# The copies of the last three expert results go from VectorE to ScalarE

### Which function is being tuned?

```python
def _moe2_ref(x, w_gate, w_noise, noise, w1, w2):
    ...
    out = np.zeros((N, D), dtype=np.float32)
    for e in range(E):
        for k in range(2):
            mask = top2[:, k] == e
            ...
            h = np.maximum(x[mask] @ w1[e], 0.0)
            out[mask] += top2_w[mask, k, None] * (h @ w2[e])
    return out.astype(np.float32)
```

### What does the change do?

ScalarE gets a function `take_last` that waits for a tile's product and for the store before, and copies the result from PSUM to `y_sb`. It does so for tiles GL-2, GL-1 and GL, each just ahead of that tile's store. VectorE's three `take_y` calls for these tiles are gone. Nothing else is changed.

```diff
@@ ScalarE
+            def take_last(g):
+
+                act.wait_ge(y_ready, g + 1)
+                act.wait_ge(y_stored, 16 * g)
+                nc.scalar.copy(y_sb[:], ps[:, y_bank(g), :]).then_inc(y_taken, 1)
+
             hidden(GL)
             end_high(GL - 1, 0)
             hidden_high(GL)
             end_high(GL - 1, 1)
+            take_last(GL - 2)
             store_y(GL - 2)
+            take_last(GL - 1)
             store_y(GL - 1)
             act.wait_ge(wmix_ready, 2)
             for r in range(ABREAST):
                 act.wait_ge(lo_got[r], 16 * T // ABREAST)
             for t in range(2, T, 3):
                 nc.scalar.mul(y_lo[t][:], y_lo[t][:], wmix[:, t, 0:1]).then_inc(lo_scaled_scalar, 1)
+            take_last(GL)
             store_y(GL)
@@ VectorE
             end_low(0)
             hidden_low(GL)
-            take_y(GL - 2)
             end_low(1)
-            take_y(GL - 1)
 
             dve.wait_ge(wmix_ready, 2)
             ...
             for t in range(T):
                 if t % 3 < 2:
                     nc.vector.tensor_scalar(y_lo[t][:], y_lo[t][:], wmix[:, t, 0:1], None, ALU.mult).then_inc(lo_scaled, 1)
-            take_y(GL)
             for t in range(T):
```

### What does the profiler show before the change?

How to read it: one execution, slowest core, us unless ns; L and a number is a source line. 1 busy time by engine, 2 the same in 40 slices (tenths; PEclk the granted TensorE clock), 3 DMA queues, 4 the chain that set the end, 5 groups by cost and what they waited for, 6 DMA issues and landing times.

```text
span 982.7 us, 18531 instructions
## 1 busy us (share of the span) xinstructions
PE 948.0 (96%) x5834; PEld 840.7 (86%) x5835; DVE 530.2 (54%) x948; ACT 327.3 (33%) x457; POOL 493.6 (50%) x715
## 2 busy tenths in 40 slices
PE   6999999999999999999979999999999999999992
PEld 6999999999999999999768888888888888888881
DVE  5555555556556556573654655454544545545437
ACT  2532333243242243332313433334333343333421
POOL 5892000100200200498668898888877887603342
PEclk9999999999999999999989999999999999999997
DMA  8622243342352253554558677665675664447858
GB/s 318 250 98 76 55 129 86 91 147 76 92 157 76 79 136 98 182 191 163 155 182 179 181 179 182 178 171 147 176 182 158 165 171 92 97 91 176 196 150 300
DMA packets 200230, 147.55 MB, mean 150 GB/s; under 512 B 166256, under 2 KB 166384, under 8 KB 200176
## 3 DMA queue, kind: packets, MB, share of 16 engines
q1 hardware_dynamic: 181696, 91.51, 36.1%
q0 software_dynamic: 12288, 44.05, 14.2%
q10 hardware_dynamic: 6192, 11.27, 3.1%
HBM read 65.80 MB, written 40.63 MB: 108 GB/s over the span
## 4 chain that ended last, share of the span: by engine, by line
PE 94%; DVE 3%; issue 1%; DMA 1%; ACT 0%; SPq 0%; DVEq 0%; ACTq 0%
PE ps L1372 24%; PE ps L1487 23%; PE ps L1385 21%; PE ps L1399 14%; PE ps L1403 7%; PE ps L1413 1%; PE ps L1341 1%; PE ps L1320 1%; DVE y_lo L1307 1%; PE ps L1349 0%; DMA QKV<-qkv 0%; DMA xT_halves<-routed_x 0%; DVE xg_part L1013 0%; ACT xg_part L694 0%; DVE hT_part L1025 0%
## 5 line engine op out<-in xcount | busy, mean ns | idle before, releaser
L1372 PE MATMUL ps<-W,xg_part 128*128 (+1 forms) x1032 | 251.7, 399 | 5.9 <-DVE xg_part L1013 5.9
L1372 PEld LDWEIGHTS ps<-W,xg_part 128*128 128x128 f32 x1032 | 195.3, 190 | 53.9 <-issue 6.7
L1487 PE MATMUL ps<-W,hT_part 128*128 (+1 forms) x1008 | 241.4, 395 | 0.0
L1487 PEld LDWEIGHTS ps<-W,hT_part 128*128 128x128 f32 x1008 | 189.7, 188 | 44.2
L1385 PE MATMUL ps<-x_part,W 128*128 128x384 f32 x1152 | 221.7, 341 | 0.5 <-DVE x_part L885 0.5
L1385 PEld LDWEIGHTS ps<-x_part,W 128*128 128x128 f32 x1152 | 200.9, 188 | 2.7 <-issue 0.7
L575 POOL TENSOR_TENSOR W<-EXraw,W 128x256 fp32r<-128x256 f32 x224 | 182.8, 846 | 4.7
L538 POOL DMA_INDIRECT routed_x<-x_halves,slot_blk x30 | 29.6, 988 | 300.8 <-DVE slot_blk L968 292.3
L1399 PE MATMUL ps<-g_part,W 128*128 128x384 f32 x768 | 150.6, 338 | 0.0
L1399 PEld LDWEIGHTS ps<-g_part,W 128*128 128x128 f32 x768 | 134.8, 188 | 0.3 <-ACT g_part L666 0.2
L571 POOL TENSOR_SCALAR W<-EXraw 128x256 fp32r<-128x256 f32 x224 | 114.7, 538 | 27.7 <-PE ps L1487 12.4
(11 more groups left out here) (186 smaller groups left out, 735.3 us busy)
## 6 DMA issues: line engine op xcount, KB each, us to landing
EXraw<-in_w POOLq DMA_DIRECT2D x24, 1024.0 KB, 6.1
QKV<-qkv SPq DMA_DIRECT2D x15, 768.0 KB, 4.5
routed_y<-y_sb ACTq DMA_DIRECT2D x43, 256.0 KB, 2.1
routed_y<-zero_tile SPq DMA_DIRECT2D x14, 768.0 KB, 3.9
Wraw<-w_moe SPq DMA_DIRECT2D x16, 512.0 KB, 9.6
EXraw<-in_w SPq DMA_DIRECT2D x8, 1024.0 KB, 5.4
out<-y_lo SPq DMA_DIRECT2D x18, 256.0 KB, 4.1
routed_x<-zero_tile SPq DMA_DIRECT2D x8, 256.0 KB, 2.3
```

Of the source, the lines that this page charges most:

```text
L1372: last = nc.tensor.matmul(dst, a(ha), b(hb), start=(opens and i == 0), stop=(closes and i == n - 1))
L1487: last = nc.tensor.matmul(ps[:, y_bank(g), :], rows[hh][:, n, :], W[hw][:, weights(slot, W1W + n * DM, DM)], start=(n == 0 and k == 0), st ...
```

### What were the times without the change?

| what | value |
|---|---|
| median of three runs | 984.35 us |
| the profiled execution | 984.22 us, span 982.7 us |
| PE (TensorE) busy | 948.0 us, 96% |
| DVE (VectorE) busy | 530.2 us, 54% |
| ACT (ScalarE) busy | 327.3 us, 33% |
| POOL (GpSimd) busy | 493.6 us, 50% |
| the chain that ended last | PE 94%, DVE 3%, issue 1%, DMA 1% |

### What did the forecast say?

Stores of `out`, begun late behind VectorE's copy, were taken to set the end. A gain of 3.4 us, put between the DMA estimate's 1.7 and the chain's 4 to 5, gave 980.9 us, range 979.0 to 982.6.

### Did it help?

The edit hardly moved the run time (-0.23%).

| | median us | range |
|---|---|---|
| before (11 executions) | 984.2 | 982.8 to 987.31 |
| changed (11 executions) | 982.08 | 980.31 to 982.66 |

The ratio is 0.9977 with a 95% interval of 0.9968 to 0.9986, which is 2.3 us less, give or take 0.9. The profiled execution of the changed kernel took 980.74 us with a span of 979.1. In a later set of runs the gain came out smaller: 981.86 us against 982.76 before, ratio 0.9989 (0.9972 to 1.0007), which by itself can't be told from nothing.

What follows compares the result with a forecast made beforehand.

Steps and rivals of the forecast that it cites:

- What bound the end: End of the kernel: SyncE's stores of `out` set the span; without VectorE's three copies mixing can start 5.5 us earlier.
- when the last gathered rows are there: Last `y_hi` gather, issued at 965.84: the last mix can't start before about 971, 4 us gain at best.
- The estimate from the DMA engines: From 958.4 us to the end: 21.1 us of full work, not done before 979.5; so 981 against 982.7.
- the chain's 4 to 5: Mixing and gathers at the end: mixing starts 5.5 us earlier, the last mix 4 us at best; gain 4 to 5.
- The way to no gain: Early stores delay the late gathers; only the DMA engines' idle sixth before 964, about 1 us, is won: 983.4 us.

### Why was the prediction right, and which terms of it were off?

The prediction said 980.9 us, a gain of 3.4, within 979.0 to 982.6, and faster by over 0.2% with a chance of 0.82. The measured median is 982.08 us, against 984.2 before: a gain of 2.1 us between the medians, and 0.9977 (0.9968 to 0.9986) as a ratio. A second set of runs gave 0.9989 (0.9972 to 1.0007), so the direction is right, and that the gain is over 0.2% is not certain.

**What bound the end, and why the change helps: right.** The prediction held that the stores of `out` set the end, and that they began late only because VectorE's program had a copy of TensorE's last result ahead of the mixing. With the copies on ScalarE the mixing began 5.1 us before TensorE's end instead of 0.6 us after it, and the first store was issued 5.7 us earlier against that end, where 5.5 was predicted. The stores then ran out earlier: from TensorE's end to the end of the span it took 17.26 us, before 19.37. That 2.1 us is the gain (1.7 in a second profile, with 17.68). Neither part of the change gave a gain that could be measured: with ScalarE taking only the last tile the time was 1.0005 (0.999 to 1.0019) of before, and with it taking only the two tiles before that one it was 1.0001 (0.9992 to 1.0011).

**The step that was mis-sized: when the last gathered rows are there.** The prediction let the last gather of `y_hi` be issued 2.5 us after TensorE's end, as before, added 1 us for the issue and 4.1 us to the landing, and so put the earliest last mixing 7.6 us after TensorE's end. It began 12.7 us after it, even later than the 11.9 of before, since both terms were off:

- The issue came 3.1 us later, 5.6 us after TensorE's end. The twelve plain scalings now met other gathers: one took 3.27 us and the next 1.72, against at most 1.28 before, and the DMA engines were 57% busy in that stretch where they had been 87%. That the scalings did it is shown by the changed kernel with them in the two-input form, where no gather took over 1.27 us.
- The landing took 6.98 us, where 4.1 was the median before (the longest was 6.5). The time to landing is counted from the start of the issue, so the 1 us added for it was counted twice; it hid a third of this.

What the late issues cost is less than they look. With the scalings 0.54 us later no gather was held, the last mixing began 2.2 us earlier than in the changed kernel, and yet from TensorE's end to the span's end it took 17.54 us. By an estimate from kernels that issue their gathers on time and start the stores 1.1 or 7.7 us before TensorE's end, the changed kernel lost 0.4 to 0.8 us by them. A longer hold is dear: with each scaling just ahead of its mixing, one gather of 8.04 us made that last part 18.63 us, and in the two-input form, without a hold, it was 15.69. The kernels that did best had the gathers on time and started the stores another 3.4 to 4.7 us earlier: with the scaling done before the gathers begin, 979.09 us (0.9967 of before) and 15.07 us; with each scaling ahead of its mixing in the two-input form, and ScalarE's scalings first, 980.17 us (0.9969) and 15.56.

**The estimate from the DMA engines: near, in part by luck.** The prediction reckoned that from 958.4 us on, 4.9 us before TensorE's end, 21.1 us of full work were left for the DMA engines, which would allow a gain of 1.7 us, and hoped for more because gathers and stores overlap. Two things that it didn't count nearly cancelled. From the same place on, the DMA engines moved 343 GB/s over the 22.2 us that were left, where before it was 301 over 24.3. But in the 4 us ahead of it, with the gathers held, they had moved 195 GB/s and not 265, so about 0.3 MB more was left over. The 21.1 us were the work at the rate of before and not a bound. That the volume counts is shown all the same: with only every second block stored, the changed kernel's last part fell by 3.5 us to 13.8. The 3.4 us chosen lay between this estimate and the chain's 4 to 5 without a measured reason, and the measurement lies near the lower end.

**The way to no gain: it happened in part.** It was to come from stores that slow the gathers' transfers, down to a gain of 1 us. Transfers did become slower: the median landing was 5.1 us instead of 4.1, and the last took 6.98. They stayed slow where gathers were issued on time (7.17 and 7.42 us for the last in the two best kernels), and those kernels still gained most. So the slower transfers took part of the gain and not nearly all of it.

**What stays open.** Which gather is held, and which is let through in 1.0 to 1.3 us, was not explained. The kernel in which ScalarE scales first, and the same kernel with a pause of VectorE before its third mixing, run the same instructions up to the second mixing; beside the twelve scalings one had a gather of 3.26 us and the other gathers of 1.28 and 1.68. So it can differ between executions of the same instructions. With the scalings 0.54 us later none took over 1.28, in one profile. What ends a hold is not settled either. A gather of 8.04 us and one of 7.02 ended 0.82 us after VectorE's row of operations; with the pause, one at the same place as the latter took 1.72 us and ended 0.82 us after the pause began. But in the changed kernel such a gather took 1.72 us too, beside mixings that stop for about 0.01 us at most, and the one of 3.27 us ended while VectorE went straight on from the scalings to the mixings.

### What carries over to other kernels?

When an engine's work moves earlier, look at what other engines do at the new time, GpSimd's DMA issues above all: here one gather was held for up to 8 us beside VectorE operations that ran without a pause. Writing the scalings in a slower form took the holds away, and alone it paid nothing (0.9984 against the changed kernel's 0.9977), because it also delayed the first store; together with an order that starts the stores earlier, 1.7 us. Where a DMA-bound end is to be shortened, both the first store and the last gather count: the three kernels with both gained 0.25 to 0.33%, those with only one of them between nothing and 0.23%. And compare profiles from a common event near the change, since everything ahead of it varied by more than the effect.

### What did the runs show of the hardware that was not expected?

- A gather from GpSimd's queue that was held ended 0.82 us after VectorE's row of operations in three profiles (the gathers took 8.04, 7.02 and 1.72 us), almost the 0.95 us that an undisturbed issue takes. Gathers of 3.26 to 3.27 us ended 0.12 us after the last plain scaling, both where mixings followed at once and where VectorE then waited.
- A gather was also held beside two-input operations alone: 7.02 us, once, beside ten mixings in a row behind twelve plain scalings. By the Trainium skill ("SBUF — State Buffer", "Who interferes with whom") a VectorE operation with two SBUF inputs contends only with a GpSimd operation that reads SBUF, and writing descriptors is inferred not to. A gather also reads its list of rows, `y_rows`, so whether this hold goes against that inference no run here shows. In the three kernels that scale in the two-input form, with rows of 25 to 30 such operations, no gather took over 1.29 us, and in the one that scales before the gathers, with a row of nine mixings, none over 1.34.
- The same section states that the loser is blocked for the whole instruction of the other. Here one gather stayed held over ten instructions of VectorE, 6.7 us, and was let go only when VectorE stopped.
